# An attention kernel with a dense layer and routed experts behind it: first loads in halves, no ones behind the second scores, other places for GpSimd's splits

### What does this kernel compute?

```python
scores = scale * np.matmul(q, k.transpose(0, 1, 3, 2))
scores = np.where(mask, scores + bias[None], -1000000000.0)   # mask: 0 <= rel < 128
attn = np.exp(scores - np.max(scores, axis=-1, keepdims=True))
attn = attn / (np.sum(attn, axis=-1, keepdims=True) + 1e-09)
x = np.matmul(attn, v)                    # then as rows of 2304 x 512
h = x @ w_in                              # 512 x 2048
g = np.where(h >= 1, h, np.where(h <= -1, 0.0, (h + 1) ** 2 / 4))
x = g @ w_out                             # 2048 x 512
# experts: only tokens with x @ w_skip > 0
```

### Which lines change?

The first tile's queries and keys are loaded in two halves of head pairs each, with a semaphore of its own for the second half. The keys of tile 2 move from ScalarE's queue to SyncE's. The ones at the start are 23 products, not 28, and the ten behind the second scores are left out. GpSimd's splits stand behind every second group: the tokens' behind 9, 11, ..., 19 (before: 11, 12, 14, 15, 17, 18), the weights' behind 20, 22, ..., 34 (before: 20, 21, 23, 24, 26, 27, 29, 30).

```diff
-WARM, WARM_ON = 28, 10
+WARM = 23
...
-        FIRST = {11 + 3 * j + k: (j, k) for j in range(TPC) for k in range(2)}
-        EARLY = {20 + 3 * b + k: (b, k) for b in range(4) for k in range(2)}
+        FIRST = {9 + 4 * j + 2 * k: (j, k) for j in range(TPC) for k in range(2)}
+        EARLY = {20 + 4 * b + 2 * k: (b, k) for b in range(4) for k in range(2)}
...
-            load_queries(sp, 0, 0, KD, "qk_first")
+            load_queries(sp, 0, 0, PAIRS, "qk_first")
+            load_queries(sp, 0, PAIRS, KD, "qk_second")
             sp.dma_start(bias_start[:, 0, 0, :], base_d[:, 0, :]).then_inc(s["base_first"], 16)
             sp.dma_start(bias_late[:, 0, 0, :], base_d[:, 2, :]).then_inc(s["base_rest"], 16)
             load_queries(sp, 1, 0, KD, "qk_in1")
             sp.dma_start(cst[:, 0:P], cst_d[:, 0:P]).then_inc(s["cst_in"], 16)
-            load_queries(sp, 2, 0, KD, "qk_in2")
+            load_tile(2)
             load_values(0)
...
-            for t in range(3):
-                load_keys(act, t, 0, KD, f"qk_in{t}" if t else "qk_first")
+            load_keys(act, 0, 0, PAIRS, "qk_first")
+            load_keys(act, 0, PAIRS, KD, "qk_second")
+            load_keys(act, 1, 0, KD, "qk_in1")
...
                     pe.wait_ge(s["qk_first"], 32)
+                elif g == 1:
+                    pe.wait_ge(s["qk_second"], 32)
...
                     scores(g)
-                if g == 1:
-                    keep_warm(WARM_ON)
```

More of the change, by code:

```diff
@@ L247, in build @@
         names = """ones_set no_keys bias_first cst_rest eps_set first_upper dve_passed pool_passed cst_in rest_in const_done empties
-            qk_in0 qk_in1 qk_in2 qk_in3 qk_in4 qk_in5 qk_in6 qk_in7 qk_first v_in0 v_in1 v_in2 v_in3 base_first base_rest base_seam bias_done
+            qk_in0 qk_in1 qk_in2 qk_in3 qk_in4 qk_in5 qk_in6 qk_in7 qk_first qk_second v_in0 v_in1 v_in2 v_in3 base_first base_rest base_seam bias_done
             scores_done shifted exp_done den_step den_first scaled pt_done pt_act pt_dve pv_done xt_copied
```

### What did one profiled run look like?

One profiled execution on the slowest core, in us unless ns is written; L12 is line 12 of the kernel. 1 busy time (PEld: TensorE's weight loads), 2 busy tenths in 40 slices (PEclk: granted clock), 3 DMA queues, 4 the chain that ended last, 5 costly groups with the idle time before them and its releaser, 6 DMA issues.

```text
span 505.3 us, 11541 instructions
## 1 busy us (share of the span) xinstructions
PE 494.9 (98%) x4047; PEld 436.7 (86%) x4047; DVE 352.2 (70%) x1045; ACT 214.8 (43%) x578; POOL 221.9 (44%) x292
## 2 busy tenths in 40 slices
PE   8899999999999999999999999999999999999995
PEld 6677777988998999989999899998899988999993
DVE  4999999636633788645888448884478864588843
ACT  4999999646524222333222342223422223322222
POOL 3989999843321233324333343333423332433333
PEclk9999999999999999999999999999999999999998
DMA  8477776930001200021000210002010002100021
GB/s 298 112 227 215 246 255 176 333 128 0 3 0 46 80 1 1 3 60 62 0 0 0 62 62 0 0 0 62 3 59 0 0 14 49 64 1 2 0 65 66
DMA packets 19150, 34.80 MB, mean 69 GB/s; under 512 B 2705, under 2 KB 3473, under 8 KB 19105
## 3 DMA queue, kind: packets, MB, share of 16 engines
q1 hardware_dynamic: 18160, 33.35, 20.7%
q10 hardware_dynamic: 432, 0.79, 0.4%
q0 software_dynamic: 512, 0.08, 0.1%
HBM read 25.47 MB, written 8.74 MB: 68 GB/s over the span
## 4 chain that ended last, share of the span: by engine, by line
PE 96%; DMA 1%; DVE 1%; issue 0%; POOL 0%; ACT 0%; DVEq 0%; ACTq 0%
PE bank L1112 14%; PE bank L1114 13%; PE bank L1113 13%; PE bank L1221 13%; PE bank L1222 13%; PE bank L1220 13%; PE both L1172 6%; PE bank L1148 6%; PE bank L1137 5%; DMA q_sb<-in_q 1%; POOL probs L447 0%; DVE both L992 0%; PE bank L1120 0%; PE both L1251 0%; DVE probs L778 0%
## 5 line engine op out<-in xcount | busy, mean ns | idle before, releaser
L503 POOL TENSOR_TENSOR g_hl<-g_tmp,g_hl 128x384 fp32r<-128x384 f32 x96 | 119.3, 1243 | 259.9 <-ACT g_hl L648 245.7
L642 ACT ACTIVATE g_tmp<-g_tmp 128x384 f32<-128x384 f32 x96 | 50.4, 524 | 210.0 <-DVE g_tmp L930 210.0
L1112 PE MATMUL bank<-xt_h,win_h 128*128 128x384 f32 x384 | 130.1, 339 | 0.4 <-issue 0.4
L1114 PE MATMUL bank<-xt_h,win_l 128*128 128x384 f32 x384 | 129.6, 337 | 0.0
L1113 PE MATMUL bank<-xt_l,win_h 128*128 128x384 f32 x384 | 129.0, 336 | 0.0
L1222 PE MATMUL bank<-wout_h,g_hl 128*128 128x512 f32 x288 | 113.7, 395 | 0.0
L1221 PE MATMUL bank<-wout_l,g_hl 128*128 128x512 f32 x288 | 113.6, 394 | 0.0
L1220 PE MATMUL bank<-wout_h,g_hl 128*128 128x512 f32 x288 | 112.7, 391 | 0.0
L930 DVE TENSOR_SCALAR g_tmp<-bank 128x384 f32<-128x384 f32 x96 | 53.0, 552 | 72.4 <-PE bank L1114 71.5
L841 DVE CUSTOM_DVE_ANT_0 both<-x_rows_sb,gates 128x512 f32<-128x512 f32 x90 | 96.6, 1115 | 0.0
L935 DVE TENSOR_TENSOR g_tmp<-bank,g_tmp 128x384 f32<-128x384 f32 x96 | 53.5, 558 | 50.6 <-ACT g_tmp L642 50.6
(11 more groups left out here) (85 smaller groups left out, 453.6 us busy)
## 6 DMA issues: line engine op xcount, KB each, us to landing
q_sb<-in_q SPq DMA_DIRECT2D x18, 256.0 KB, 4.0
v_sb<-in_v SPq DMA_DIRECT2D x18, 256.0 KB, 3.2
x_rows<-x_rows_sb SPq DMA_DIRECT2D x5, 769.5 KB, 5.6
k_sb<-in_k SPq DMA_DIRECT2D x15, 256.0 KB, 4.3
out<-x_rows_sb SPq DMA_DIRECT2D x5, 768.0 KB, 3.6
gates<-in_gs_rows SPq DMA_DIRECT2D x3, 768.0 KB, 4.9
win_raw<-in_w_in SPq DMA_DIRECT2D x8, 256.0 KB, 4.8
wout_raw<-in_w_out SPq DMA_DIRECT2D x8, 256.0 KB, 4.0
```

The lines of the kernel that those rows point to most:

```text
L503: nc.gpsimd.tensor_tensor(g_hl[:, f % 4, 1, :], g_tmp[:, f % 2, :], g_hl[:, f % 4, 0, :].bitcast(F32), ALU.subtract).then_inc(s["g_lo"], 1)
L1112: pe.matmul(dst, ah, bh, start=(i == 0), stop=False)
L1114: last = pe.matmul(dst, al, bh, start=False, stop=end)
```

### How fast was the old version?

| | before |
|---|---|
| time, median of 3 runs (lowest, highest) | 505.48 us (504.42, 508.71) |
| the profiled execution: its time, its span | 507.04 us, 505.3 us |
| busy over the span: PE, PEld, DVE | 494.9, 436.7, 352.2 us |
| busy over the span: ACT, POOL | 214.8, 221.9 us |
| chain that ended last, by engine | PE 96%; DMA 1%; DVE 1% |
| PE busy in 0 to 12 us, 12 to 20 us | 10.11, 6.75 us |
| PE busy in 80 to 100, 100 to 120, 120 to 140 us | 20.00, 20.00, 19.64 us |

### Did it help?

New time over old: 1.0084, so slower.

The changed kernel took 510.64 us (median of 6 runs, 508.66 to 511.20) beside 505.58 us for the kernel before (6 runs, 504.42 to 508.71). The ratio is 1.0084, 95% interval 1.0050 to 1.0118: slower by 4.2 us of 505.6, with 2.5 to 6.0 us in the interval. (The ratio is that of the means; the two medians lie 5.1 us apart.) The forecast was 507.6 us, 2.1 us slower, in a range of 505.4 to 510.2: 4.2 us on 505.6 are 509.8 and lie inside, the median of 510.64 lies 0.4 us above it.

The account below looks back on a forecast made before the run. TensorE was taken to bound the kernel from 14.1 us on. The sum was 505.5 - 1.1 (start) + 3.2 (stand before the first dense product) = 507.6 us, range 505.4 to 510.2, with 0.88 on within 1%.

Parts of the forecast that it names:

- The wait: End of attention: first dense product stands for the fourth lower weight split, now behind group 34, until 92.2 us; 3.2 us lost.
- The clock behind the pause: After TensorE's stand at the first dense product: products run slower for a while; no size, only allowed for in the upper end.
- The start: First 14 us: earlier third scores, then denominators and GpSimd's scaling follow; 1.1 us gained at 14.1 us.
- half the bytes in front: First loads of queries and keys, landing 4.03 us after issue: 0.5 to 0.6 us off, an estimate.
- the ten products with ones left out: Ahead of the third scores: VectorE ends the first group's shifts some 0.7 us before the ones end, so scores start earlier.
- a little for GpSimd's slopes: Before GpSimd's scaling in the first 14 us: slopes standing in between take a small, unsized part off the gain.
- even splits bring nothing: Middle of attention: spreading the other splits moves nothing, as GpSimd wasn't on the chain; 1.5 us gained only in the faster case.

### Why was the prediction right in its direction and short in its size?

**Main cause.** The kernel is slower because the new table puts the fourth lower weight split behind group 34, and the first dense product, which counts four of them, waits 3.27 us for it, beside no wait in the kernel before; the pause drops the granted clock from 2.4 to 1.2 GHz, which costs 1.59 us more. With the old table put back alone the kernel took 506.42 us beside 506.76 of before (ratio 0.9986); with the new table alone on the old kernel 511.10 us (ratio 1.0077).

**The wait: right.** The forecast held that TensorE must stand still until GpSimd has scaled group 34 and made the split behind it. It added one scaling of 1.62 us and one lower split of 1.27 us to the moment of the reciprocal and came to 3.2 us; measured 3.27 us, in the changed kernel and with the new table alone on the old kernel alike. It worked because that chain starts at a value that VectorE makes late, not at GpSimd's own queue: GpSimd was idle for 0.67 us ahead of it. Nor was it given back: TensorE is busy without a break from there to 120 us.

**The clock behind the pause: a term that was missing.** The forecast named it only as a reason for the upper end of its range. Measured: nine of the first twelve products at 0.32 us, not 0.17 us, and slower transposes behind them, together 1.59 us. When TensorE was given 54 products with ones in the same wait, the clock stayed at 1.00 and the products took 0.17 us, with the same work on GpSimd and the DMA engines beside them; the kernel took 509.89 us (ratio 1.0071). The Trainium skill, "TensorE: Matmul & The Clock Gate", section "HAM oscillation — how this bites in real kernels", tells that matmuls start cold, at half the clock, behind a wait long enough for the clock to be taken back. This trace agrees as to the level, 0.50 behind a pause of 3.27 us, but not wholly as to the start: the second product still took 0.18 us.

**The start: mis-sized.** The forecast took 1.1 us off the first 14 us, 0.5 to 0.6 us for half the bytes in front and some 0.7 us for the ten products with ones left out; the two profiles differ by 0.19 us at the second transposes. Three things were wrong. First, the scores did start earlier (3.80 us against 5.06), but the first shift needs the bias too, and that, now issued behind one load more, could be used from 6.64 us on instead of 5.20: the first shift starts at 7.22 us, 0.34 us later than before. Second, without the ones the third group's shifts start at 10.28 us instead of 10.89, but this is as early as VectorE is through with the shifts that began with the bias; the third scores no longer hold them. (The forecast also read 0.7 us between the end of the first group's shifts and the end of the ones; the rows have 8.08 and 9.08 us, so 1.0.) Third, "a little for GpSimd's slopes": the second group's reciprocal starts 0.61 us earlier (11.59 us against 12.20), but GpSimd makes slopes of a bias up to 12.09 us, so its scaling starts only 0.28 us earlier (12.19 against 12.47) and the second transposes 0.19 us earlier. With the weights' table put back and the changed start kept, the chain of waits shows this path:

```profile
1.80 4.80 DMA bias_start<-in_base
...
11.23 0.83 POOL bias_late L438
...
12.15 1.63 POOL probs L448 x4
...
13.91 0.95 PE bank L1152 x6
```

In the three traces with the changed start VectorE begins with the bias at 6.64, 6.63 and 6.39 us and the second transposes begin at 13.95, 13.91 and 13.68 us, 7.3 us later each time. By these traces the bias set the start there (in the changed kernel TensorE's own work ahead of the transposes ends within 0.1 us of that moment); no run moved the bias alone.

The gain couldn't have been read from one trace anyway. "The ten products with ones hold TensorE for 1.18 us" was one execution. In another trace with the same code at the start (the old kernel with the new weights' table), TensorE had its full rate early (1.53 us for the first 32 scores, not 2.84), the ten took 0.73 us, the third scores waited for VectorE instead, and the second transposes began at 12.89 us, not 14.14. So the same code differs by 1.25 us between two executions; that is more than the gain that was forecast.

Without the ones TensorE stands still for some 2 us ahead of the third scores, and in the three traces with the changed start the granted clock falls to 0.50 soon after (at about 9.9, 9.1 and 8.7 us, worked out from its means of 0.97, 0.54 and 0.83 over the microsecond of the fall); the two traces that keep the ones record no fall there. That the missing ones cause it was not tried by itself. It cost next to nothing at the second transposes: in two of the three TensorE waited 0.27 and 0.35 us for GpSimd's scaling, and in the changed kernel that scaling ended at 13.83 us (12.19 and four of 0.41 us), 0.1 us ahead of the transposes. By the times, all of the change but the weights' table brings 0.7 us by the ratio of 0.9986, and its interval (0.9963 to 1.0009) holds zero.

**The middle: right that even splits bring nothing, as far as it shows.** The 0.78 us between the two profiles are a pause of the profile before, inside a block of scores at 40.4 us, that ends with "issue" and not with GpSimd (the step of that group took 3.05 us, where 2.29 is usual); with the old weights' table put back on the changed kernel there is such a pause too, at 51.9 us. What it is stays open.

**The sum.** Forecast: -1.1 + 3.2 = +2.1 us. Profiles, up to the second dense product: -0.19 - 0.78 + 3.27 + 1.59 = +3.89 us; the spans differ by 3.5 us. Times: +4.2 us. The direction was right because the wait was; the two terms that were wrong, 0.9 us too much at the start and 1.6 us too little behind the wait, both made the forecast too low. The profiles were taken of single executions, and that of the kernel before (507.04 us) is 1.5 us above its median, so their sum agrees with the times only roughly.

### What carries over to other kernels?

Before work is spread out on an engine with time to spare, look at its last piece: who waits for it, and when can it begin at the earliest? Here the sum of that one chain gave the wait within 0.1 us. A wait of TensorE of some 3 us should be priced with the slow products behind it; here they added half as much again. Where a step needs two loads, look which of them lands last before the other is moved forward: here the scores came 1.26 us earlier and the step behind them 0.34 us later. And a gain of 1 us at the start can't be read from one trace when the same code varies by more there.

### What did the runs show of the hardware that was not expected?

The granted clock that the profile writes says little before its first change. In the run in which the first bias was loaded ahead of the second half of the queries it is written as 1.00 from 10 to 13 us, while 16 scores take 1.56 us, the duration that the changed kernel shows at a written 0.50. At the start the durations have to be read, not the clock's row. The Trainium skill, "TensorE: Matmul & The Clock Gate", section "Seeing it yourself", warns that the clock's events in a trace are not wholly reliable. This trace agrees in so far as its written clock and its durations contradict each other; whether an event is wrong or missing it doesn't show.

The moment of the fall differs between executions. In the changed kernel it came at about 91.9 us (a mean of 0.93 from 91 to 92 us), some 0.5 us into the first dense product, whose second matmul still took 0.18 us. With the new weights' table on the old kernel, behind a pause of the same 3.27 us, it came at about 90.1 us (a mean of 0.54 from 90 to 91 us), 0.5 us ahead of the first dense product, whose first matmul then took 0.66 us. At the start of the changed kernel TensorE had paused for 1.9 us up to 8.55 us and worked again for 0.9 us, and the fall came at about 9.9 us. So products that begin at full rate behind a pause don't show that the pause was free.
